# Attention and two expert layers on one core: other banks for the first batch's sums, norms in the next round, weight splits at the begin of a tile

**Profiler page.** How to read it: one execution, slowest core, us unless ns; L and a number is a source line. 1 busy time by engine, 2 the same in 40 slices (tenths; PEclk the granted TensorE clock), 3 DMA queues, 4 the chain that set the end, 5 groups by cost and what they waited for, 6 DMA issues and landing times.

```text
span 1107.7 us, 24935 instructions
## 1 busy us (share of the span) xinstructions
PE 1039.0 (94%) x5786; PEld 892.1 (81%) x5787; DVE 608.4 (55%) x1721; ACT 425.7 (38%) x734; POOL 191.3 (17%) x292
## 2 busy tenths in 40 slices
PE   3779788998999999979999999999999999999997
PEld 3779788877888888868888877888888888888886
DVE  6797888674756658576666553622234223425422
ACT  1344354634435445355363324422233223333421
POOL 3232342530100101011101010110002100201111
PEclk9998989899999999989999999999999999999999
DMA  9787782642521613426434114742116211625440
GB/s 234 202 191 202 211 264 71 229 153 87 200 74 58 218 67 129 151 67 239 151 123 141 58 45 137 243 152 71 66 47 218 81 66 47 219 88 200 142 160 26
DMA packets 109941, 153.12 MB, mean 138 GB/s; under 512 B 53127, under 2 KB 69511, under 8 KB 109904
## 3 DMA queue, kind: packets, MB, share of 16 engines
q1 hardware_dynamic: 86304, 72.01, 22.7%
q0 software_dynamic: 22384, 80.62, 20.9%
q10 hardware_dynamic: 1216, 0.04, 0.1%
HBM read 122.59 MB, written 31.10 MB: 139 GB/s over the span
## 4 chain that ended last, share of the span: by engine, by line
PE 81%; DVE 10%; issue 5%; DMA 2%; ACT 1%; SPq 1%; DVEq 0%; POOL 0%; ACTq 0%; POOLq 0%
PE ps L1334 32%; PE ps L1354 31%; PE ps L1366 5%; PE ps L550 3%; PE ps L1327 2%; PE ps L582 2%; PE ps L1383 2%; PE ps L605 1%; PE ps L1375 1%; DVE xb L776 1%; PE ps L564 1%; DVE t L713 1%; DVE ek L737 1%; DMA kb<-in_k 1%; PE ps L592 1%
## 5 line engine op out<-in xcount | busy, mean ns | idle before, releaser
L1354 PE MATMUL ps<-wts,hs 128*128 (+1 forms) x1608 | 403.7, 400 | 3.2 <-DVE x L1499 1.7
L1334 PE MATMUL ps<-wts,xs 128*128 (+1 forms) x1608 | 379.6, 392 | 9.7 <-DVE wts L1476 7.1
L1334 PEld LDWEIGHTS ps<-wts,xs 128*128 128x128 f32 x1608 | 303.6, 189 | 74.3 <-issue 10.9
L1354 PEld LDWEIGHTS ps<-wts,hs 128*128 128x128 f32 x1608 | 293.1, 189 | 62.7 <-issue 4.0
L1282 ACT ACTIVATE hr<-ps 128x512 f32<-128x512 f32 x134 | 79.9, 597 | 233.3 <-PE ps L1334 230.0
L1481 DVE TENSOR_TENSOR xs<-ps,xs 128x512 fp32r<-128x512 f32 x68 | 47.0, 692 | 213.3 <-ACT xs L1239 213.3
L1246 ACT CAST hs<-ps 128x512 fp32r<-128x512 f32 x134 | 78.3, 586 | 206.5 <-PE ps L1354 137.8
L1487 DVE TENSOR_TENSOR hs<-ps,hs 128x512 fp32r<-128x512 f32 x134 | 92.0, 687 | 102.4 <-ACT hs L1246 96.6
L1476 DVE TENSOR_TENSOR wts<-stage,wts 128x2048 f32 x48 | 107.6, 2285 | 0.0
L291 POOL DMA_DIRECT2D stage<-in_w x52 | 39.3, 756 | 384.6 <-DVE wts L1476 363.5
L1232 ACT CAST wts<-stage 128x2048 f32 x48 | 89.1, 1909 | 0.3
(11 more groups left out here) (221 smaller groups left out, 1007.1 us busy)
## 6 DMA issues: line engine op xcount, KB each, us to landing
stage<-in_w POOLq DMA_DIRECT2D x52, 1024.0 KB, 7.3
xa<-rows SPq DMA_DIRECT2D x68, 256.0 KB, 2.8
xring<-rows SPq DMA_DIRECT2D x67, 258.0 KB, 2.9
vaug<-in_v SPq DMA_DIRECT2D x72, 128.0 KB
kb<-in_k SPq DMA_DIRECT2D x8, 1024.0 KB, 6.4
qb<-in_q SPq DMA_DIRECT2D x8, 1024.0 KB, 8.4
stage<-in_w SPq DMA_DIRECT2D x4, 1024.0 KB, 12.1
rows<-padrow SPq DMA_DIRECT2D x15, 258.0 KB, 2.8
```

The source lines that it names most:

```text
L1334: i = nc.tensor.matmul(ps[:, 1 + half, :], xs[:, a, c, :], wts[:, bass.ds(x & 1, 1), w, c * F + half * 512:c * F + half * 512 + 512].rearr ...
L1354: i = nc.tensor.matmul(ps[:, bank, :], hs[:, a, c, :], wts[:, bass.ds(x & 1, 1), w, KC * F + c * D:KC * F + (c + 1) * D].rearrange("p o n ...
```

**Starting point.**

| | before |
|---|---|
| median of 3 runs | 1113.98 us (1109.69 to 1115.52) |
| the profiled execution: its own time / its span | 1109.46 us / 1107.7 us |
| PE busy | 1039.0 us (94%) |
| DVE busy | 608.4 us (55%) |
| ACT (ScalarE) busy | 425.7 us (38%) |
| PE busy from 60 to 105 us, from 105 to 150 us | 36.93 us, 35.94 us of 45 |
| PE busy from 256 to 700 us, from 700 us to the end | 430.70 of 444.00 us, 401.99 of 407.70 us |

**Task.**

```python
q_s = exp(q - max(q, -1)); q_s = q_s / (sum(q_s, -1) + 1e-9)      # batch 8, heads 8, seq 576, dim 64
k_s = exp(k - max(k, 2));  k_s = k_s / (sum(k_s, 2) + 1e-9)
kv = einsum('bhsd,bhse->bhde', k_s, v)
x = einsum('bhsd,bhde->bhse', q_s, kv)                              # as rows: 4608 x 512
# first mixture, for rows with x @ w_skip > 0; the others stay as they are
e = argmax(x @ w_gate); x = x + softmax(x @ w_gate)[e] * (relu(x @ w1[e]) @ w2[e])
# second mixture: norms in the router
xn = x / (norm(x) + 1e-6); en = emb / (norm(emb) + 1e-6)
e = argmax(xn @ en.T / tau); out = gate[e] * (relu(x @ w1b[e]) @ w2b[e])
```

**Modification.**

1. The sums of an even batch go to banks 0 and 1 or 2 and 3, those of `mm`'s output for the row blocks, and `kv` of the next even batch is issued right behind `mm` of row block 8, ahead of `x_T` and `logits`; the wait for both `k_subtract` of the round is gone, a wait for `x_out` is added.
2. `norms(n)` moves from the end of round `n` into round `n + 1`, behind the first `x_out`, and its square root takes other operations, one less in each of three passes.
3. `choose_lead` moves from row block 2 to row block 6 of round 2.
4. In the expert stages `high_part` runs ahead of each of the two relus of a tile instead of behind both, and `low_part` at the begin of the tile instead of the end. ScalarE's `squares` and `lexp` come one tile later.

```diff
-        kv_ps = ps[:, 6:8, :].rearrange("p a n -> p (a n)")[:, 0:PAIRS * KV_STEP].rearrange("p (r n) -> p r n", n=KV_STEP)
+        def kv_ps(b):
+            first = 6 if b % 2 else 2 * (b // 2 % 2)
+            return ps[:, first:first + 2, :].rearrange("p a n -> p (a n)")[:, 0:PAIRS * KV_STEP].rearrange(
+                "p (r n) -> p r n", n=KV_STEP)
...
                 if pairs[0] == 0:
-                    pe.wait_ge(s["ksub"], 1 if b == 0 else b + 2 - b % 2)
                     pe.wait_ge(s["ek"], b + 1)
+                    if b % 2 == 0 and b > 0:
+                        pe.wait_ge(s["xev"], G * (b // 2) - 1)
...
+                    if j == G - 1 and not last:
+                        kv(nxt, (0, 1, 2, 3))
...
                 if not last:
-                    kv(nxt, (0, 1, 2))
-                if not last:
                     x_T(n, G - 1)
                     logits(n, G - 2)
                     logits(n, G - 1)
-                    kv(nxt, (3,))
...
-            norms(0)
             for n in range(1, SUP):
...
                 x_out(n, 0)
+                norms(n - 1)
                 choose(n - 1)
...
                 place(n - 1)
-                if n == 2:
-                    choose_lead(dve, st, 0)
...
                 x_out(n, 6)
+                if n == 2:
+                    choose_lead(dve, st, 0)
+                x_out(n, 7)
...
                     q_max(n + 1, 1)
-                    norms(n)
...
+                ahead, _ = spread(act, [(0, 0, high_part), (1, 2, high_part)])
+                amid, _ = spread(act, [(0, 1, high_part), (1, 3, high_part)])
...
-                lag1, lag2, lag2b = (lagging(act, n) for n in (1, 2, 2))
+                lag2, lag2b, lag3 = (lagging(act, n) for n in (2, 2, 3))
...
                     for half in range(2):
+                        if plan:
+                            (amid if half else ahead)(x, t)
                         act.wait_ge(z["mm1"], 2 * g + half + 1)
...
-                    if after_rows:
-                        after_rows()
-                    if plan:
-                        at_tile(x, t)
+                    if first_step:
+                        first_step()
+                    if second_step:
+                        second_step()
+                    if third_step:
+                        third_step()
                     h_high(g, 0)
...
                     first_step, second_step, between = routes or routing(g)
+                    if plan:
+                        at_tile(x, t)
                     if not late_rows:
                         xs_low(g + 1)
...
                     h_low(g, 1)
-                    if plan:
-                        at_tile(x, t)
```

More of the change, by code:

```diff
@@ L49 @@
 SQRT_SEED = 532487669
+TWICE = 1 << 23
 class Steps:
@@ L75, in newton_sqrt, with newton_sqrt_twice @@
         st.then(dve.tensor_scalar(half_y, y, 0.5, None, ALU.mult))
[L76 to L80, removed]
+        st.then(dve.scalar_tensor_tensor(y, t, half_s, half_y, ALU.mult, ALU.add))
+def newton_sqrt_twice(dve, st, y, s, t, twice_s):
+    st.did(dve.tensor_scalar(twice_s, s, 2.0, None, ALU.mult))
+    st.then(dve.tensor_scalar(t.bitcast(U32), s.bitcast(U32), 1, None, ALU.logical_shift_right))
+    st.then(dve.tensor_scalar(y.bitcast(U32), t.bitcast(U32), SQRT_SEED + TWICE, None, ALU.add))
+    for _ in range(3):
+        st.then(dve.reciprocal(t, y))
+        st.then(dve.tensor_tensor(t, t, twice_s, ALU.mult))
+        st.then(dve.scalar_tensor_tensor(y, y, 0.5, t, ALU.mult, ALU.add))
 def program(nc, q, k, v, w_skip, w_gate, emb, tau, w1, w2, out):
@@ L226, in program @@
         nt = sb("nt", [P, G], F32, tmp)
-        half = sb("half", [P, 2, G], F32, tmp)
+        twice = sb("twice", [P, G], F32, tmp)
         lg = sb("lg", [P, G, 2, E], F32, tmp)
@@ L549, in kv @@
                     for n, (slot, g) in enumerate(KV_CHUNKS[b % 2]):
-                        i = nc.tensor.matmul(kv_ps[:, r, 0:2 * (DH + 1)],
+                        i = nc.tensor.matmul(kv_ps(b)[:, r, 0:2 * (DH + 1)],
                                              ek[:, slot, 2 * r:2 * r + 2, :].rearrange("p h d -> p (h d)"),
@@ L649, in attention_tensor @@
                         kv(2 * n + 1, (0, 1, 2))
+                    if j == 2 and not first:
                         kv(2 * n + 1, (3,))
+                    if j == G - 1 and not last:
+                        kv(nxt, (0, 1, 2, 3))
                     if j == 1 and first:
@@ L757, in kv_normal @@
                     dve.wait_ge(s["mm"], G * (b // 2 - 1) + (5 if x == 0 else G))
-                st.then(dve.tensor_scalar(ksum[:, :], kv_ps[:, :, DH], EPS, None, ALU.add))
+                sums = kv_ps(b)
+                st.then(dve.tensor_scalar(ksum[:, :], sums[:, :, DH], EPS, None, ALU.add))
                 st.then(dve.reciprocal(ksum[:, :], ksum[:, :]))
@@ L761, in kv_normal @@
                     pr, cols = slice(t * DH, (t + 1) * DH), slice(t * (DH + 1), t * (DH + 1) + DH)
-                    i = dve.tensor_tensor(kvn[pr, x, :, cols], kv_ps[pr, :, cols],
+                    i = dve.tensor_tensor(kvn[pr, x, :, cols], sums[pr, :, cols],
                                           ksum[pr, :].unsqueeze(2).to_broadcast([DH, PAIRS, DH]), ALU.mult)
@@ L782, in norms @@
                 dve.wait_ge(s["ssq"], G * (n + 1))
-                newton_sqrt(dve, st, nrm[:, :], ssq[:, n % 2, :], nt[:, :], half[:, 0, :], half[:, 1, :])
-                st.then(dve.tensor_scalar(nrm[:, :], nrm[:, :], EPS_NORM, None, ALU.add))
+                newton_sqrt_twice(dve, st, nrm[:, :], ssq[:, n % 2, :], nt[:, :], twice[:, :])
+                st.then(dve.tensor_scalar(nrm[:, :], nrm[:, :], 0.5, EPS_NORM, ALU.mult, ALU.add))
                 st.then(dve.reciprocal(nt[:, :], nrm[:, :]))
@@ L920, in attention_vector @@
                     first_low(1)
-                x_out(n, 7)
                 x_out(n, 8)
@@ L1232, in high_part @@
                     nc.scalar.copy(chunk_of(0, x + 1, c), stage[:, c * WCH:(c + 1) * WCH]).then_inc(w_hi[c], 1)
-                at_tile, after = spread(act, [(0, 0, high_part), (0, 1, high_part), (1, 2, high_part), (1, 3, high_part)])
+                _, after = spread(act, [(0, 0, high_part), (0, 1, high_part), (1, 2, high_part), (1, 3, high_part)])
+                ahead, _ = spread(act, [(0, 0, high_part), (1, 2, high_part)])
+                amid, _ = spread(act, [(0, 1, high_part), (1, 3, high_part)])
                 def xs_high(t):
@@ L1270, in scalar_part @@
                 sent = behind(act, OUT - 1)
-                lag1, lag2, lag2b = (lagging(act, n) for n in (1, 2, 2))
+                lag2, lag2b, lag3 = (lagging(act, n) for n in (2, 2, 3))
                 def routing(g):
-                    return ((lambda: lag2(g, x2_T)), (lambda: lag2b(g, lexp)), (lambda: lag1(g, squares))) if route else [None] * 3
+                    return ((lambda: lag2(g, x2_T)), (lambda: lag3(g, lexp)), (lambda: lag2b(g, squares))) if route else [None] * 3
                 def tile(x, t, g, x1, plan, routes=None, within=None, late_rows=False):
-                    after_rows, between, at_end = routes or routing(g)
+                    first_step, second_step, third_step = routes or routing(g)
                     for half in range(2):
+                        if plan:
+                            (amid if half else ahead)(x, t)
                         act.wait_ge(z["mm1"], 2 * g + half + 1)
@@ L1287, in tile @@
                         xs_high(g + 1)
-                    if after_rows:
-                        after_rows()
-                    if plan:
-                        at_tile(x, t)
+                    if first_step:
[4 more added lines that the diff above has]
+                        third_step()
                     h_high(g, 0)
-                    if between:
-                        between()
                     h_high(g, 1)
@@ L1297, in tile @@
                         xs_high(g + 1)
-                    if at_end:
-                        at_end()
                 def last_routing(e):
-                    return ((lambda: lag2(None, x2_T)) if e < 2 else None, (lambda: lag2b(None, lexp)) if e < 2 else None,
-                            (lambda: lag1(None, squares)) if e < 1 else None)
+                    return ((lambda: lag2(None, x2_T)) if e < 2 else None, (lambda: lag3(None, lexp)),
+                            (lambda: lag2b(None, squares)) if e < 2 else None)
                 def early_tile(x, g, x1, e):
```

**Forecast.** PE and DVE were taken to wait in turns in the attention, with DVE limiting after the change, and PE to be nearly always busy in the expert stages. 10 + 5 = 15 us off 1113.98 gave 1099 us, range 1090 to 1108.

**Effect.** The edit hardly moved the run time (-0.43%).

| | before | after |
|---|---|---|
| median of 17 runs each | 1110.50 us (1108.89 to 1116.20) | 1106.76 us (1101.45 to 1110.57) |
| ratio to before | | 0.9957, 95% interval 0.9942 to 0.9972 |
| span of the profiled execution | 1107.7 us | 1104.0 us |
| PE busy | 1039.0 us (94%) | 1042.4 us (94%) |
| DVE busy | 608.4 us | 604.9 us |

The change makes the kernel 0.43% faster, 3.7 us by the medians. With 17 runs the median of before is 1110.50 us and not 1113.98. 15 us were forecast.

A forecast was written before the change was run, and what follows sets the result against it.

The forecast's parts named there:

- The expert stages, forecast at -5 us: Expert stages: PE nearly always busy, so the early split gains only PE's wait for it; 5 us left after the collision.
- one place where PE waits 7.06 us: After an expert with a single tile: low parts come late; split at the tile's begin, the first two chunks are ready in time.
- the later collision: Same place: the other two chunks still come at the end and meet the next tile's splits before its relu; 2 us lost.
- in all other tiles the split hides behind matmuls: Expert stages, every other tile: the split hides behind matmuls before as after, so no time was priced there.
- The attention, forecast at -10 us: Four attention rounds: 3.3 us gained at each of three changes of round, 10 us in all.
- One step held: Between attention rounds: norms go behind `kv_normal` and the first `x_out`, sums start earlier; PE starts the round about 5 us sooner.
- The step behind it: Attention: DVE, with the same norms before `choose`, limits the rest; it gains waits it loses, less a new 1 to 2 us.
- choose_lead "only moves": Last full attention round: `choose_lead` only moves within it, and the first weights still have time to land.
- The other side: Before each relu, ScalarE's split holds PE 1.5 us in each of 24 splitting tiles: 36 us lost, 1135 us; slower: chance 0.04.

**Why the prediction was wrong.**

Tiles of 128 rows are counted from 0 through both expert stages. Tile 31 is the last of three tiles of the second stage that run before its table of experts is needed. "In the trace" means the start of a tile's first layer against the kernel before.

**The main cause of the outcome.** The change pays 9.3 of its 12.7 us back where the first expert stage ends and the second begins, and 6.9 of these 9.3 come from ScalarE's exponential of the routing logits, which was put one tile later. For the stage's last tile this makes it the last thing before the table of the second stage: DVE waits 5.46 us for it, the table, the last output and the next rows come later by the same, PE waits, and PE's next matmuls run at a mean clock of 0.72. With that one exponential taken a tile earlier, and nothing else altered, the changed kernel took 1100.16 us (four runs, ratio 0.9879, interval 0.9821 to 0.9937) against 1106.76 us (0.9957). With the late exponential alone, the kernel before became slower by 7.5 us (ratio 1.0067). The other 2.4 us stay when that exponential is back in time and are absent when it alone is late. There DVE makes a low part of the weights ahead of the next tile's rows, PE waits 1.98 us for the rows, and 24 matmuls take 7.34 us instead of 5.73. This part is read from the traces; no run undoes the early low part alone.

**The expert stages, forecast at -5 us, measured +3.5.** The expert stages of the change, with the attention of before, took 1114.91 us (ratio 1.0032). The prediction priced the weight split only: one place where PE waits 7.06 us, less 2 us for the later collision. That term was about right. The split at the tile's begin removed the wait and gained 6.8 us there, and in the tile behind it PE waited 2.0 us for relus that stood behind splits, as priced. The first stage as a whole gave 5.7 us in the trace of the change, and 4.8, 3.2 and 2.9 in the three other traces with the same split. What failed was the claim that in all other tiles the split hides behind matmuls and nothing changes. It costs 2.4 us at the start of the second stage. And the diff also moved two steps of the routing one tile back, a term that the prediction left out; one of them, the exponential, cost 6.9. In the middle of a stage its delay is free, and even needed: with the exponential back between the two `h_high` and the split still early, ScalarE waited 6.06 us for the logits in a splitting tile, and the kernel took 1111.47 us. At the end of a stage there is no later tile to hide it in.

**The attention, forecast at -10 us, measured -6.7.** With the attention part alone the kernel took 1104.80 us (ratio 0.9940, interval 0.9913 to 0.9966, so 3.8 to 9.7 us). One step held: the norms no longer stand ahead of the normalised sums, and `mm`'s wait for these fell from 11.1 to 1.0 us. The step behind it failed. DVE was to do the same norms as before and to gain the waits that it loses, 3.3 us at each of three changes of round. From the start of a round's last `q_max` to the third `x_out` of the next round DVE gained 4.8, 4.0 and 0.9 us in the trace. Its idle time in these stretches changed by -1.7, -0.8 and +2.2 us, so by almost nothing in all. What it gained is the norms themselves: at their new place no subtraction of GpSimd runs beside them, and each of the three took 3.14 or 3.15 us instead of 6.25 to 6.39, in every trace with the changed attention. The prediction had nothing of this in its sum, so it is in part luck that its 10 us come as near to the measured interval as they do. No run tests it apart from the other steps. At the third change nearly nothing was left, since DVE stood idle 4.7 us for the round's first `mm`, which began late and took 1.94 us instead of 1.06, at a mean clock of 0.61 from 168.1 to 172.5 us. With `choose_lead` put back, and so no wait of PE ahead of `kv`, this `mm` took 1.94 us too, so why the clock falls there stays open.

**choose_lead "only moves".** This was wrong in its rows, and the runs show no effect on the time. At the new place it took 7.2 us and not 3.2, since its first operation lasted 4.41 us instead of 0.15, and PE waited 5.2 us. But put back alone, in the changed kernel, it gave 1106.06 us: PE then waited 3.65 us at the old place and ran 16 us at half the clock.

**The other side.** The way to a slower kernel that was named, ScalarE's split in front of each relu holding PE for 1.5 us in every splitting tile, is hardly there. One tile, behind the expert with a single tile, had such a wait, of 1.63 us; at most of the first tiles of an expert the split costs 0.4 us (tiles 10, 15 and 25 in the differences of the two timelines).

**The number.** The 1099 us were counted from 1113.98 us, the median of three runs; with 17 runs the kernel before takes 1110.50 us. So 3.5 us of the way from 1113.98 to the measured 1106.76 are no effect of the change: 15 us were forecast, and 3.7 measured.

**What to carry to other kernels.**

When a software pipeline gets one stage deeper, its middle shows only the gain, and the price stands at its end: look for what waits for the last item, here a table that a whole stage needs, and let the last item take the short way. Read a diff for every step that it reorders, also the cheap ones, and ask of each who waits for it in the first and the last tile. When an operation moves, look also at what the other engines do beside it at the old and at the new place: here the norms became half as long by moving. And where two changes are made for each other, as the early split and the late exponential, undoing one of them everywhere tests both at once; undo it only where it is suspected.

**What the runs showed of the hardware.**

- A tensor operation of DVE on 1x8 elements, with both inputs in SBUF, lasted 4.41 us when it was issued 0.74 us after the first of five subtractions of GpSimd; it ended with the last of them (154.56 against 154.54 us). In a second trace it lasted 4.40 us. In two more, where it was issued about 1.5 us after the first subtraction, it lasted 0.54 and 0.56 us and ended with the second one. It lasted 0.15 us where GpSimd had none running. The norms of before, beside four such subtractions, had four operations of 0.85 to 0.98 us that took 0.11 to 0.17 us otherwise. The wait is part of the operation's busy time in the trace and shows as idle nowhere. The Trainium skill states, on the page "SBUF — State Buffer", section "Who interferes with whom", that a DVE instruction with two SBUF inputs contends with a GpSimd instruction that reads SBUF. The traces agree for the operations with two inputs, and in two of them one DVE operation ended only with the fifth GpSimd instruction. Operations of the norms with a single input were slowed as well: one took 0.85 us instead of 0.11.
- The same instructions of the attention ended at quite different times in executions of different kernels. The first matmul of the experts started at 206.5, 207.9, 209.4 and 211.6 us in four kernels with the changed attention, and at 213.4, 216.1 and 216.7 us in three with the old one. The means, 208.9 and 215.4 us, differ by 6.5 us, near the timed 6.7, but one pair of traces could have shown anything from 1.8 to 10.2. In the stretch from 58 to 118 us the mean granted clock was 0.96 in one of them and 0.86 in another.
